# Nine of a tile's MLP steps moved from the block inversion into the merges and apply steps of the chunk rounds

### What is the reference?

```python
def _attn_ref(q, k, v, beta):
    k_n = k / (np.linalg.norm(k, axis=-1, keepdims=True) + 1e-06)
    state = np.zeros((B, H, D, D), dtype=np.float32)
    for t in range(S):
        kt, vt, bt = (k_n[:, :, t], v[:, :, t], beta[:, :, t, None])
        y[:, :, t] = np.einsum('bhd,bhde->bhe', q[:, :, t], state)
        v_old = np.einsum('bhde,bhd->bhe', state, kt)
        state = state + bt[:, :, :, None] * np.einsum('bhd,bhe->bhde', kt, vt - v_old)

def _moe_ref(x, w_in, w_out):             # 384 -> 2048 -> 384
    r = np.maximum(x @ w_in, 0.0)
    return ((r * r) @ w_out)

def _moe2_ref(x, w1, w2, w3, w_out):      # 384 -> 768 -> 384
    h = np.maximum(np.maximum(x @ w1, x @ w2), x @ w3)
    return (h @ w_out)
```

### What was edited?

One step each is placed behind merge32, merge64 and apply of every chunk, in the six tiles of the loop and in the tile after it. The window, which takes what is left of the 32 steps, falls from 26 to 17 steps in the loop and from 23 to 14 in the tile after it.

```diff
-        FILL = [(0, 0, 0, 2, 0, 0, 0, 0), (0, 0, 0, 2, 0, 0, 0, 0), (0, 0, 0, 2, 0, 0, 0, 0)]
-        FILL_END = [(0, 0, 0, 2), (0, 0, 0, 2), (0, 0, 0, 5)]
+        FILL = [(1, 1, 1, 2, 0, 0, 0, 0), (1, 1, 1, 2, 0, 0, 0, 0), (1, 1, 1, 2, 0, 0, 0, 0)]
+        FILL_END = [(1, 1, 1, 2), (1, 1, 1, 2), (1, 1, 1, 5)]
```

### What does the profiler show before the change?

One profiled execution on the slowest core, in us unless ns is written; L12 is line 12 of the kernel. 1 busy time (PEld: TensorE's weight loads), 2 busy tenths in 40 slices (PEclk: granted clock), 3 DMA queues, 4 the chain that ended last, 5 costly groups with the idle time before them and its releaser, 6 DMA issues.

```text
span 1575.7 us, 24261 instructions
## 1 busy us (share of the span) xinstructions
PE 1308.4 (83%) x9264; PEld 1232.4 (78%) x9264; DVE 729.6 (46%) x1233; ACT 440.8 (28%) x908; POOL 261.9 (17%) x185
## 2 busy tenths in 40 slices
PE   3059598986998698969888986998599999999998
PEld 3058497876888686968787876888588899999998
DVE  6933573376247435733583376247432222322222
ACT  1121152233224221422242233224234512222221
POOL 3500050033004100500150033004001300000000
PEclk9996697688788677968796787688688999999999
DMA  5312211121131122111301121131102310100000
GB/s 153 106 29 61 57 21 30 45 69 20 30 70 44 21 50 65 29 31 44 88 12 38 45 69 20 30 70 44 21 11 66 106 46 31 30 30 30 30 25 20
DMA packets 113957, 72.34 MB, mean 46 GB/s; under 512 B 80080, under 2 KB 107728, under 8 KB 113488
## 3 DMA queue, kind: packets, MB, share of 16 engines
q1 hardware_dynamic: 113872, 71.06, 17.7%
HBM read 50.59 MB, written 20.45 MB: 45 GB/s over the span
## 4 chain that ended last, share of the span: by engine, by line
PE 53%; DVE 27%; DMA 11%; issue 4%; ACT 3%; SPq 1%; DVEq 0%; POOLq 0%; POOL 0%; ACTq 0%
PE att L985 31%; PE hid L985 15%; DVE kb L779 8%; PE acc L985 6%; DMA kqt<-in_kq 3%; DVE kb L807 3%; DVE kb L795 3%; DVE tb L783 3%; DMA kb<-t_blocks_scratch 2%; DVE tb L811 2%; DVE kb L800 2%; DMA t_blocks_scratch<-tb 2%; DMA gb<-a_blocks_scratch 1%; DVE am L755 1%; DMA a_blocks_scratch<-am 1%
## 5 line engine op out<-in xcount | busy, mean ns | idle before, releaser
L483 POOL TENSOR_TENSOR act_lo<-act,act_hi 128x384 fp32r<-128x384 f32 x128 | 166.2, 1299 | 803.1 <-ACT act_hi L532 800.2
L985 PE MATMUL att<-kb,am 32*64 32x32 f32 x768 | 63.9, 263 | 158.5 <-DVE sbd L824 144.7
L985 PEld LDWEIGHTS att<-kb,am 32*64 32x64 f32 x768 | 61.4, 186 | 166.5 <-issue 166.5
L985 PE MATMUL hid<-x_hi,w_in_hi 128*128 128x384 f32 x384 | 138.8, 361 | 26.0 <-DVE x_lo L912 22.4
L985 PE MATMUL hid<-x_lo,w_in_hi 128*128 128x384 f32 x384 | 135.4, 353 | 0.0
L985 PE MATMUL hid<-x_hi,w_in_lo 128*128 128x384 f32 x384 | 135.4, 353 | 0.0
L985 PE MATMUL acc<-act_hi,w_out_hi 128*128 128x384 f32 x384 | 130.2, 339 | 0.5 <-POOL act_lo L483 0.5
L985 PE MATMUL acc<-act_lo,w_out_hi 128*128 128x384 f32 x384 | 128.9, 336 | 0.0
L985 PE MATMUL acc<-act_hi,w_out_lo 128*128 128x384 f32 x384 | 128.9, 336 | 0.0
L779 DVE TENSOR_TENSOR kb<-tb,gb 96x2 f32<-96x2 f32 (+14 forms) x120 | 118.1, 984 | 4.1
L532 ACT ACTIVATE act_hi<-act 128x384 fp32r<-128x384 f32 x176 | 92.2, 524 | 94.9 <-PE acc L985 71.7
(11 more groups left out here) (116 smaller groups left out, 2898.8 us busy)
## 6 DMA issues: line engine op xcount, KB each, us to landing
kqt<-in_kq SPq DMA_DIRECT2D x48, 192.0 KB, 3.5
x_raw<-x_scratch SPq DMA_DIRECT2D x16, 576.0 KB, 4.0
kb<-in_k_blk SPq DMA_DIRECT2D x8, 576.0 KB, 4.2
kn<-in_k_tok SPq DMA_DIRECT2D x24, 192.0 KB, 2.6
xb<-in_v_tok SPq DMA_DIRECT2D x48, 96.0 KB, 3.1
x_scratch<-yt SPq DMA_DIRECT2D x48, 96.0 KB, 2.7
x_scratch<-x_out SPq DMA_DIRECT2D x8, 576.0 KB, 3.7
out<-x_out SPq DMA_DIRECT2D x8, 576.0 KB, 3.0
```

The costliest lines, as they stand in the source:

```text
L483: nc.gpsimd.tensor_tensor(act_lo[:, f % 2, :], act[:, f % 2, :], act_hi[:, f % 2, :].bitcast(F32), ALU.subtract).then_inc(gl_set, 1)
L985: return nc.tensor.matmul(dst, lhsT, rhs, start=start, stop=stop)
```

### How long did it take before?

| | before |
|---|---|
| time, median of 3 (lowest to highest) | 1574.08 us (1566.85 to 1578.27) |
| span of the profiled execution | 1575.7 us |
| TensorE busy | 1308.4 us (83%) |
| VectorE busy | 729.6 us (46%) |
| ScalarE busy | 440.8 us (28%) |
| GpSimd busy | 261.9 us (17%) |
| chain that ended last: TensorE / VectorE / DMA / issue | 53% / 27% / 11% / 4% |

### Faster or slower?

Change in run time: +5.6%.

| | before | changed |
|---|---|---|
| time, median (lowest to highest) | 1575.39 us (1566.85 to 1578.27, 4 runs) | 1664.67 us (1655.97 to 1669.38, 4 runs) |
| ratio to before, 95% interval | | 1.0557 [1.0513, 1.0602] |
| span of the profiled execution | 1575.7 us | 1654.1 us |

The account below looks back on a forecast made before the run. VectorE's inversion chain bounds the window, TensorE's small matmuls the chunks. +2 us a chunk, +6 a tile, less 1 in the window, is +5 for each of seven tiles, +35 us: 1608 us, range 1560 to 1655 us.

Parts of the forecast that it names:

- the window would gain little from fewer steps: In each tile's window: nine steps fewer mostly lengthen TensorE's idle time; fewer GpSimd halves may give back about 1 us.
- the chunks have no wait to fill but one of 0.67 us: In the chunks: small matmuls are nearly the whole chain, 19.86 us in one piece, with only 0.67 us wait before state.
- The price of the steps: In each chunk: two steps at 3.1 us, the third at 1.56 less the 0.67 us wait, together 7.1 us.
- the give-back: In merge64 and apply: a clock rising one or two phases earlier gives back 2 to 6 us a chunk, taken as 5.
- The strongest way to the other side: In every chunk: steps hold the clock at 1.00, -2 us a chunk, about 1525 us; faster by over 1%: 0.15.

### Why was the prediction wrong?

In the names used here, a step is nine large matmuls of the MLP; the window is the time in which VectorE inverts a tile's blocks; a tile then has three chunks, each with the small matmuls of merge32 and merge64, and then apply and state.

The main cause of the slowdown, 1575.39 to 1664.67 us (5.6%): nine MLP steps of each of seven tiles went from a stretch in which TensorE had idle time to one in which TensorE itself is the chain, and there two of every three ran at half clock. A chunk's three steps take 3.06, 2.99 and 1.69 us, 7.74 us together, and what the chunk's other phases give back is 3.23 us. That makes +4.51 us in each of 21 chunks, +95 us, of which the window and the steps behind state return 13 us.

- That the window would gain little from fewer steps was right. It fell by 1.0 us a tile (45.56 to 44.61 us), the very estimate made, and with 11 GpSimd instructions in most windows where there were 17: VectorE's eight large products of a window took 11.3 us before and 10.2 us after.
- That the chunks have no wait to fill but one of 0.67 us was right. With one step behind merge32 alone the kernel took 1620.5 us, behind merge64 alone 1606.9 us, behind apply alone 1586.8 us, against 1573.35 us: no position was free, and the one with the wait was the cheapest (+0.9%).
- The price of the steps was right. It was put at 3.1, 3.1 and 1.56 less 0.67 us, 7.1 us a chunk; measured, less the same wait, 7.07 us.
- The step that failed is the give-back: "merge64 and apply give back 2 to 6 us, and I take 5". Measured, merge64 gave back 0.79 us and apply 2.37 us, of which 0.67 us is the wait already counted; with 0.08 us in state that is 2.6 us. The mechanism was right and its size was not: 5 us a chunk for 2.6, over 21 chunks about 50 of the 57 us missed. Merge64 was quick (under 4.7 us) in only 8 of 21 chunks, since the step ahead of it brought the clock up in time in only those; in the other 13 it took 5.76 us as before, and the full clock came only as apply began, 0.6 us into it on the mean of all chunks where it had come 3.9 us into it without the change. Those 13 gave back 1.7 us each. Even the 8 gave back only 4.0 us each, so 5 us was more than any mix of the two could give.
- The strongest way to the other side, that the steps hold the clock at full through every chunk, did not come about. It was tried from a better start: with the window's steps spread by waits up to its end and one step directly ahead of the next merge32, merge32 runs at full clock (3.69 us for 5.25); all three steps added to that kernel cost 84 us more, 4.0 us a chunk. The step behind merge32 was still slow in 18 of 21 chunks. The clock fell as merge32 ended, and where it had come back for merge64 it fell once more for the step behind that (3.01 us on the mean).

How the loss divides was shown by two more runs. With the same nine steps all behind state, at full clock and away from the merges, the kernel took 1638.1 us, +67 us: that much is standing on the chain. With the change's steps cut to a third of their matmuls, ScalarE's and GpSimd's share untouched, it took 1620.6 us, +47 us: the side engines are not the main cause.

On the clock gate the Trainium skill ("TensorE: Matmul & The Clock Gate", section "Why this matters for your kernels") advises to leave no gaps of idle TensorE between bursts of matmuls. The trace agrees where there was a gap: with the window's last eight steps held back, 3.09 us of idle time stood ahead of merge32, and the clock was 0.50 behind it. It adds a case that advice does not cover: in the kernel with the spread steps and one step ahead of merge32 the clock fell to 0.60 in a stretch in which the profile has TensorE busy for 5.00 of 5.00 us, mostly with merge64's small matmuls (64x64).

What stays open: why one step behind merge32 ran at full clock in 9 of 21 chunks when it was the only one added to that kernel, and in 3 of 21 when the other two were added as well. The merge32 ahead of it took about the same time in both (3.65 and 3.78 us). Their windows differ, with 21 and 15 steps, but no run changed that alone.

### What carries over to other kernels?

Filler work belongs where the engine that runs it waits, and a phase that reads as fully busy at half clock has no room for it, however small its matmuls are. Price such a step at the clock of the place, and count on an earlier rise of the clock only as often as the trace shows one. Where small matmuls lose the clock, dense work directly ahead of them is worth more than work between them: spreading the window's steps up to its end and putting one more directly ahead of the next merge32 gave 1531.6 us against 1577.5 us, a ratio of 0.9731 [0.9692, 0.9769].

### What did the runs show of the hardware?

- The granted clock fell with TensorE busy throughout, by the profile: 0.60 over a 5.00 us stretch of small fp32 matmuls that followed 4.00 us at 1.00, with no idle time in either (merge32 and then merge64, in the kernel of 1531.6 us).
- A step that costs no time can still earn some. Taking one step out of each of 12 waits for the next keys, into idle time elsewhere, made the kernel 1.0% slower (1593.7 us): the wait grew to about 2 us, and behind it scores and merge32 ran at a lower clock (in one chunk 0.77 and 0.50 across scores and 0.50 in merge32).
- Moving GpSimd's products away from VectorE's small ones, by holding the changed kernel's last eight steps of a window back, shortened the latter: in one window they took 755 ns on the mean and not 925 ns, over seven windows 732 and not 855 ns. The smallest, of 96x2 elements, took 0.16 us in the one window where no GpSimd instruction ran beside it, and 0.86 us on the mean of the six where one did, in the kernel before. The Trainium skill ("GPSIMD Engine Reference", section "8. Key points") says that GpSimd shares its SBUF interfaces with VectorE and contends with instructions that have two SBUF inputs, as these have. The trace agrees.
